# Three load and three store slots, for four and two, in a spectral mixer's transform

### What does this kernel compute?

```python
X = np.fft.rfft(x, axis=1)                       # over the 3136 tokens
x = np.fft.irfft(X * (filt_r + 1j * filt_i), n=3136, axis=1)

h = x.transpose(0, 2, 1) @ U @ V                 # rank 32 over the tokens
u = x + h.transpose(0, 2, 1)
x = u + np.maximum(u @ w_ch1, 0) @ w_ch2         # "a": 256 -> 1024 -> 256

xn = (x - mean(x)) / np.sqrt(var(x) + 1e-6) * g_ln
out = x + np.maximum(xn @ w_ch1b, 0) @ w_ch2b    # "b": 256 -> 1024 -> 256
```

### What does the change do?

The two constants that count the slots, and the semaphores with them, of the transform of batches 1 to 3. All else follows from them: item number `n` uses slots `n % IN` and `n % OUT`, its load waits for the split of item `n - IN`, and its copy for the store of item `n - OUT`. The bytes of the slots together are the same.

```diff
-IN, OUT, FILTERS, W_IN, W_PARTS, PARTS = 4, 2, 2, 2, 3, 2
+IN, OUT, FILTERS, W_IN, W_PARTS, PARTS = 3, 3, 2, 2, 3, 2
```

### Where does the old version spend its time?

One profiled execution on the slowest core, in us unless ns is written; L12 is line 12 of the kernel. 1 busy time (PEld: TensorE's weight loads), 2 busy tenths in 40 slices (PEclk: granted clock), 3 DMA queues, 4 the chain that ended last, 5 costly groups with the idle time before them and its releaser, 6 DMA issues.

```text
span 1419.8 us, 22234 instructions
## 1 busy us (share of the span) xinstructions
PE 1373.6 (97%) x8696; PEld 1224.7 (86%) x8696; DVE 819.5 (58%) x1487; ACT 531.8 (37%) x963; POOL 345.0 (24%) x278
## 2 busy tenths in 40 slices
PE   7987699999999999999999999999999999999998
PEld 6776589989888898988888898998888989899887
DVE  2964667864544578774445478785445555555443
ACT  4444344443444334434434434344432232222222
POOL 2312245542212154441212245441200000000000
PEclk7988799999999999999999999999999999999999
DMA  9436565455355364555354555646432133221200
GB/s 200 122 97 192 141 181 146 127 139 145 107 146 151 100 176 129 144 128 141 103 143 129 138 154 129 160 114 152 112 101 75 31 75 89 75 56 42 60 15 23
DMA packets 277571, 166.52 MB, mean 117 GB/s; under 512 B 189872, under 2 KB 246196, under 8 KB 277324
## 3 DMA queue, kind: packets, MB, share of 16 engines
q1 hardware_dynamic: 277468, 165.11, 43.9%
HBM read 97.81 MB, written 67.24 MB: 116 GB/s over the span
## 4 chain that ended last, share of the span: by engine, by line
PE 90%; DVE 6%; DMA 2%; issue 1%; ACT 1%; POOL 0%; SPq 0%; DVEq 0%; ACTq 0%; POOLq 0%
PE all_bank L104 16%; PE all_bank L105 16%; PE all_bank L106 16%; PE all_bank L1212 12%; PE all_bank L1214 12%; PE all_bank L1213 12%; DMA pre_in<-in_x 1%; PE all_bank L1125 1%; PE all_bank L1124 1%; PE all_bank L1058 1%; PE all_bank L1228 1%; DVE pre_direct L820 1%; DMA all_chunks<-in_moe_w_ch 1%; DVE pre_direct L821 1%; DVE pre_cross L823 1%
## 5 line engine op out<-in xcount | busy, mean ns | idle before, releaser
L1212 PE MATMUL all_bank<-all_w_parts,all_hidden_hi 128*128 128x256 f32 x1568 | 441.4, 282 | 0.0
L1214 PE MATMUL all_bank<-all_w_parts,all_hidden_hi 128*128 128x256 f32 x1568 | 440.3, 281 | 0.0
L1213 PE MATMUL all_bank<-all_w_parts,all_hidden_lo 128*128 128x256 f32 x1568 | 440.3, 281 | 0.0
L944 DVE SCALAR_TENSOR_TENSOR all_hidden_lo<-all_bank,all_hidden_hi 128x512 fp32r<-128x512 f32 (+1 forms) x400 | 270.0, 680 | 290.6 <-ACT all_hidden_hi L714 289.9
L714 ACT ACTIVATE all_hidden_hi<-all_bank 128x512 fp32r<-128x512 f32 (+1 forms) x400 | 235.8, 589 | 452.2 <-PE all_bank L106 452.0
L104 PE MATMUL all_bank<-all_turned_lo,all_w_parts 128*128 128x512 f32 (+1 forms) x800 | 315.2, 394 | 6.0 <-DVE all_turned_lo L938 5.8
L105 PE MATMUL all_bank<-all_turned_hi,all_w_parts 128*128 128x512 f32 (+1 forms) x800 | 314.0, 392 | 0.0
L106 PE MATMUL all_bank<-all_turned_hi,all_w_parts 128*128 128x512 f32 (+1 forms) x800 | 313.6, 392 | 0.0
L1212 PEld LDWEIGHTS all_bank<-all_w_parts,all_hidden_hi 128*128 128x128 f32 x1568 | 295.3, 188 | 3.1 <-issue 1.0
L1213 PEld LDWEIGHTS all_bank<-all_w_parts,all_hidden_lo 128*128 128x128 f32 x1568 | 295.6, 189 | 1.9
L1214 PEld LDWEIGHTS all_bank<-all_w_parts,all_hidden_hi 128*128 128x128 f32 x1568 | 295.3, 188 | 0.0
(11 more groups left out here) (116 smaller groups left out, 1434.0 us busy)
## 6 DMA issues: line engine op xcount, KB each, us to landing
all_chunks<-tokens_scr SPq DMA_DIRECT2D x24, 512.0 KB, 4.3
out_y<-all_chunks SPq DMA_DIRECT2D x24, 512.0 KB, 3.0
x_scr<-all_xn SPq DMA_DIRECT2D x23, 512.0 KB, 2.9
all_blocks<-x_scr SPq DMA_DIRECT2D x184, 64.0 KB, 2.5
u_scr<-all_chunks SPq DMA_DIRECT2D x19, 512.0 KB, 3.7
all_blocks<-u_scr SPq DMA_DIRECT2D x152, 64.0 KB, 2.6
all_in<-in_x SPq DMA_DIRECT2D x42, 224.0 KB, 3.2
a_scr<-all_out SPq DMA_DIRECT2D x42, 224.0 KB, 2.3
```

The source lines that it names most:

```text
L944: dve.scalar_tensor_tensor(hidden_lo[:, m, 0:w], ring[e % 4][:, 0:w], 0.0, hidden_hi[:, m, 0:w].bitcast(F32), ALU.max, ALU.subtract).then_ ...
L1212: pe.matmul(to, hidden_hi[:, m, token], lo, start=m == 0, stop=False)
L1213: pe.matmul(to, hidden_lo[:, m, token], hi, start=False, stop=False)
L1214: done = pe.matmul(to, hidden_hi[:, m, token], hi, start=False, stop=m == M - 1)
```

### How fast was the old version?

| | |
|---|---|
| median of three runs | 1420.68 us |
| the profiled execution | 1421.6 us, span 1419.8 us |
| TensorE (PE) busy | 1373.6 us, 97% |
| VectorE (DVE) busy | 819.5 us, 58% |
| ScalarE (ACT) busy | 531.8 us, 37% |
| GpSimd (POOL) busy | 345.0 us, 24% |

### What happened to the run time?

The edit hardly moved the run time (+0.34%).

The kernel with three and three slots took 1425.95 us (median of six runs, 1423.44 to 1427.41) against 1421.53 us (six runs, 1418.57 to 1423.12) for the kernel before: the ratio is 1.0034, 95% interval 1.0021 to 1.0047. It is slower, by 4.4 us between the medians. The profiled execution took 1423.44 us, span 1421.7 us.

The account below looks back on a forecast made before the run. TensorE bounds the kernel from the second step to the last but one; in the first step's last part the second late matrix's chain does. 1420.7 + 3.6 = 1424.3 us, 8 times in 10 between 1421.5 and 1427.0.

Parts of the forecast that it names:

- From the second step on nothing changes, since TensorE is busy there.: Second step to last but one: TensorE busy 59.73 of 60 us in the first stretch, so no slot can earn anything.
- Load 12 waits for the split of column 9, and the blocks and the matrix move with it by 3.6 us.: Batch 1, sync queue: load 12 needs the split ending at 154.82; blocks start at 155.18, matrix at 160.85, not 157.24.
- The next load, of column 13: Sync queue, behind load 12, the blocks and a store: load 13 waits for nothing more, its split being over by then.
- All of it lies on the chain.: Last part of first step: the matrix's 3.6 us delay lies wholly on the chain through VectorE, ScalarE and TensorE.
- the sum: Whole kernel: 1420.7 + 3.6 = 1424.3 us, the time before plus the matrix's later issue.
- the 8.74 us: Second late weight matrix: issued at 157.24 us, it takes 8.74 us, and VectorE can only start at 166.01.
- the base, 1420.7 us: Whole kernel: the starting time of 1420.7 us, to which the forecast adds 3.6 us.
- The strongest way to not slower: Second late matrix: issued later, it meets emptier DMA queues, lands in about 5.5 us, not 8.74; time stays 1421 us.
- The third store slot takes away one wait of ScalarE beside the chain.: Last part of first step: the third store slot removes one ScalarE wait, which stands beside the matrix's chain.

### Why was the prediction right?

The main cause: a load slot comes free when GpSimd has split the item in it into a high and a low part, so with three load slots the load of column 12 of batch 1 waits in the sync queue for the split of column 9 in place of column 8. Eight block loads with 4.2 us of issue, two stores and another load stand behind it, and last the second late weight matrix, which goes out 6.2 us after that split ends in place of 2.4. VectorE waits for this matrix at the end of the first step and turns the next chunk behind it; ScalarE rounds that chunk ahead of its copy of column 12, and TensorE's column 13 waits for that copy. From VectorE's start on the matrix to TensorE's column 13 it takes 5.70 us in both kernels (166.01 to 171.71 before, 167.74 to 173.44 after), so the delay reaches TensorE in full. Adding that one wait to the kernel before, with its four load and two store slots, made it 4.5 us slower (1425.17 against 1420.72 us, ratio 1.0029, interval 1.0020 to 1.0038); the whole change makes it 4.4 us slower (1.0034, 1.0021 to 1.0047).

Point by point:

- *From the second step on nothing changes, since TensorE is busy there.* It held. TensorE is busy 1051.79 of the 1055 us from 205 to 1260 us in both kernels, and from column 13 to the end of the span the profiled executions take 1248.1 us before (1419.8 - 171.71) and 1248.3 after (1421.7 - 173.44). The load waits do grow there: the loads of the row stage, which waited for no split before, now wait 35.0 us in 15 waits. The column loads wait 25.0 us in place of 10.0. They cost nothing. And no copy of ScalarE waits for a store there, in either kernel. The windows of the kernel before and of the kernel after (us, PE busy with its count, then the other engines, granted clock, DMA share, GB/s):

```profile
205.00:1260.00 1055.00, 1051.79 (x6769) 945.45 (x6769) 623.66 (x1124) 404.52 (x730) 286.94 (x228) 1.00 0.46 121
```

```profile
205.00:1260.00 1055.00, 1051.79 (x6772) 945.51 (x6771) 624.54 (x1124) 404.57 (x730) 287.45 (x229) 1.00 0.46 122
```

- *Load 12 waits for the split of column 9, and the blocks and the matrix move with it by 3.6 us.* It held: the matrix is issued 3.7 us later (6.15 - 2.42, counted from the end of that split). The next load, of column 13, was forecast not to wait, and goes out right behind the store ahead of it (157.10 + 0.48, then 157.63).

- *All of it lies on the chain.* It held. What VectorE waited for from 140 to 205 us, in the kernel before and in the kernel after:

```profile
DVE all_w_parts L917 <- DMA all_chunks<-in_moe_w_ch: 9.0, 1, 9.0
```

```profile
DVE all_w_parts L917 <- DMA all_chunks<-in_moe_w_ch: 13.1, 1, 13.1
```

  The wait is 4.1 us longer. Of that 3.7 us are the later issue, and 0.4 us come from the matrix's own time to VectorE's start on it, 9.15 us against 8.77. This is the term the sum left out: it took the 8.74 us as fixed, and forecast 3.6 us where the profiled executions show 4.1 and the medians 4.4. The 0.3 us between these two lie within the interval, which runs from 3.0 to 6.7 us. The time forecast, 1424.3 us, lies 1.65 us under the measured 1425.95; about half of that is the base, 1420.7 us from three runs where the six have 1421.5.

- *The strongest way to not slower was that the later matrix meets emptier queues and lands in 5.5 us.* It didn't: 9.13 us on the chain, no shorter than before.

- *The third store slot takes away one wait of ScalarE beside the chain.* Half right. The wait for a store is still there, 1.2 us in place of 2.1, at another column. The slot is not idle, though: with three load slots and two store slots ScalarE's copies wait 5.8 us, because the stores now leave behind the loads. Those waits lie beside the chain: the last ends 0.6 us after VectorE began on the matrix, and ScalarE then waits another 0.96 us for the chunk that VectorE turns. This kernel was 3.6 us slower than before (1424.30 against 1420.72 us; 1.0024, 1.0015 to 1.0034), so the third store slot neither causes the loss nor reduces it measurably.

That most of the loss lies in the order of the queue, and not in the number of slots as such, is shown by two kernels that keep the three and three slots. With the block loads issued one place earlier, ahead of load 12's wait, the matrix went out 3.7 us after the split and the time was 1421.92 us, 1.2 us over the kernel before (1.0009, 1.0000 to 1.0018). With the block loads behind the matrix it went out after 3.1 us and the time was 1422.49 us, 1.8 us over (1.0013, 1.0004 to 1.0022); there the blocks became the last thing that VectorE waits for, by 1.55 us. The 0.6 and 1.3 us by which the matrix still went out later than before were not taken away by either order.

The Trainium skill, in "DMA: Bandwidth & Descriptors", section "Anatomy of one DMA — SWDGE (gpsimd) path", says that a wait on a semaphore happens on the issuing sequencer, before anything reaches the DMA engines. The trace agrees for the sync queue used here: while load 12 waited for the split of column 9, nothing behind it was issued. The blocks do not hang on that split: put ahead of load 12 they went out 3.2 us before it ended, and behind load 12 they went out 0.4 us after.

### What carries over to other kernels?

A queue that issues in program order turns a slot's wait into a wait for everything behind it, so before a slot is taken away, look at what stands behind each of its loads and who needs that last. A buffer can be one slot short for 1200 us at no cost, and cost its price in one place where the busiest engine has nothing else to do. Where the slot has to go, it can be enough to move a long run of issues ahead of the new wait: here that gave back most of the loss.

### What did the runs show of the hardware?

Issues add up in one queue. Eight block loads of 64 KB took 4.2 us of the sync queue, about 0.53 us each, where each lands in 2.6 us (median). Issued behind the 1 MB matrix the same eight took 9.7 us, from 0.49 to 2.90 us each, while the matrix was on its way (issued at 156.76, VectorE's start on it at 166.00); why an issue takes longer there is not shown. The Trainium skill, in "DMA: Bandwidth & Descriptors", section "Issuing engines are not separate DMA queues", calls the sequencer's time to initiate a transfer usually small relative to the transfer. For one block load the trace agrees, 0.53 us beside 2.6; but the eight together held up what stood behind them. With the three and three slots the matrix went out 6.2 us after the split of column 9 with the blocks ahead of it, and 3.1 us after with the blocks behind it.
